# Fused attention and two expert stages: one expert tile moved beside the routing of the last tokens, and two units' low parts split on GpSimd

## The chip, the cores and the metric

One of the eight cores of one Trainium2 chip runs the program. The metric is the device time of one execution in microseconds (us), the median of repeated runs. Lower is better. A profiled execution gives the trace; its span is the time between its first and last instruction.

## The reference

```
attention: 4 batches x 8 heads, 576 positions, head size 64, block-causal mask (64 x 64 blocks), softmax
x  = rows of 2304 tokens x 512
x  = max(x@w1, x@w2, x@w3) @ w_out                 # 512 -> 768 -> 512, all tokens
do = (x @ w_skip) > 0                              # tokens that are computed at all
e  = argmax(x @ w_gate)  (8 experts);  g = softmax(x @ w_gate)[e]
out[token] = x[token] + do * g * (relu(x @ W1[e]) @ W2[e])     # 512 -> 1024 -> 512 per expert
```

Everything is float32. With the inputs drawn here the last stage keeps only a part of the tokens: 532 of 2304, with 0, 0, 153, 69, 60, 116, 17 and 117 of them for the eight experts.

## The kernel before, in words

Matrix products in float32 are made of three products of rounded halves: high x high, high x low, low x high. So each weight has a high part (a rounded copy) and a low part (the original minus the high part, made by one subtraction).

The program has three stages. Attention runs over 16 pairs of heads. The first MoE stage runs over six blocks of 384 tokens (`moe_block`, L1237 for TensorE, L953 for VectorE, L568 for GpSimd, L730 for ScalarE); a block has six steps `j` of three up-products, and then three down-products of 128 tokens each (`tt`). Beside block i the 128-token tiles of block i-1 are routed: VectorE makes nine dot products per tile (`dots`), picks the expert (`choose`, L899) and, with a prefix count from TensorE (`position`, L1198), a row in a list per expert (`file`, L915); GpSimd writes token number and gate to that row of `token_list` in DRAM by an indirect DMA (`scatter`, L557). The token tiles 15, 16 and 17 of the last block are routed at the end, their logits coming from TensorE (`turn`, `logits_of`).

Then VectorE works out tables (L1004 to L1050): how many 128-row tiles each expert needs, where each tile's list begins, which tile needs a new set of weights. The tables give `slots_ready` and `sets_ready`.

The third stage loops over those tiles (L1337 for TensorE). For tile i: SyncE loads the list's rows, GpSimd gathers the token rows into `xg` by an indirect DMA (`gather`, L593), TensorE transposes them, ScalarE and VectorE make high and low parts (`x_hi`, `x_lo`), and TensorE makes 12 groups of four matmuls with the expert's four weight units: units 0 and 1 are the two halves of the up-projection, units 2 and 3 those of the down-projection. VectorE adds the skip input (`yo`, L1101) and GpSimd scatters the result to `out` (L634). `hid` is the hidden layer, with its own high and low parts.

A set of weights is four units of 128 x 2048. `raw` holds two sets as loaded. ScalarE writes the high parts (`unit_hi`, L775) as soon as TensorE is done with the unit of the tile before. The low parts of units 0, 1 and 2 are VectorE's (`unit_lo`, L1058), that of unit 3 is GpSimd's (`split_last_unit`, L615).

Every engine runs its own list of instructions in order. GpSimd's for one tile is: gather of tile i+2, scatter of tile i's result, split of unit 3 for tile i+1, wait for the scatter's landing, copy of the next row numbers (`put_rows`, L620), and so on. Before the loop, the first set is loaded on a guess: the first expert that any of the token tiles up to then has chosen (`guess_first`, L938). If the guess holds (`tab_hit`), the load is used.

Of the kernel before, what the change touches and what calls it, by code (L numbers as in the profile page):

```python
# [11 lines left out]
F32 = mybir.dt.float32  # L12
F32R = mybir.dt.float32r
# [68 lines left out]
REGION = TOKENS  # L82

NTILE_MAX = (TOKENS - E) // P + E
NSLOT = NTILE_MAX + 2

UC = 2048


def build(nc, qT, kT, v_main, v_tail, wpack, w9, w9t, wexp, out):  # L90
# [3 lines left out]
    with ExitStack() as ctx:  # L94
# [24 lines left out]
        guess = sb("guess", [1, 1], F32)  # L119
        tab_guess = sb("tab_guess", [1, 1], I32)  # L120
        tab_hit = sb("tab_hit", [1, 1], I32)
# [61 lines left out]
        assert (4 + 4 + 4) * UC == 2 * WUNITS * WCOLS and 4 * UC <= DC * TOKENS  # L183
        wH = [sb(f"wH{u}", [P, 4, UC // 4], F32R, c) for u in range(4)]
        wL = [sb(f"wL{u}", [P, 4, UC // 4], F32R, c) for u in range(4)]
        raw = sb("raw", [P, 2, 4, UC], F32, c)
        gt = sb("gt", [1, E, NT], F32, c)
        slot_e = sb("slot_e", [1, NSLOT], F32, c)
        slot_start = sb("slot_start", [1, NSLOT], F32, c)
        slot_rel = sb("slot_rel", [1, NSLOT], F32, c)  # L190
        live = sb("live", [1, NSLOT], F32, c)
        new_set = sb("new_set", [1, NSLOT], F32, c)
        zero_slot = sb("zero_slot", [1, NSLOT], F32, c)
        tab_raw = sb("tab_raw", [1, NSLOT], I32, c)
        flip = sb("flip", [1, NSLOT], F32, c)
        set_odd = sb("set_odd", [1, NSLOT], F32, c)
        total = sb("total", [1, 1], F32, c)
        past = sb("past", [1, NSLOT, E], F32, c)
        past_tiles = sb("past_tiles", [1, NSLOT, E], F32, c)
        rows = sb("rows", [P, NSLOT, 2], I32, c)  # L200
        rows_get = sb("rows_get", [P, 2], I32, c)
        rows_put = sb("rows_put", [P, 2], I32, c)
        xg = sb("xg", [P, D], F32, c)
        x_keep = sb("x_keep", [P, 2, D], F32, c)
# [5 lines left out]
        yo = sb("yo", [P, D], F32, c)  # L210
# [69 lines left out]
        guess_in = sem("guess_in")  # L280
# [10 lines left out]
        ex_lo3 = sem("ex_lo3")  # L291
# [28 lines left out]
        def raw_set(u, sets):  # L320

            return raw[:, ds(sets % 2, 1), u, :].rearrange("p o n -> p (o n)")
# [34 lines left out]
        def _(sp):  # L357
# [64 lines left out]
            sp.wait_ge(xs_done, DC * NB)  # L422
# [15 lines left out]
            load_rows(0)  # L438
            hit = sp.value_load(tab_hit[0:1, 0:1], min_val=0, max_val=1)
            sp.wait_ge(guess_in, 16 * 4)  # L440

            with sp.If(hit):
                for u in range(4):
                    sp.sem_inc(raw_in[u], 16)  # L444
            with sp.Else():
                e0 = sp.value_load(tab_e[0:1, 0:1], min_val=0, max_val=E - 1)
                for u in range(4):
                    load_unit(e0, u, 1, raw_in[u])

            sp.wait_ge(put_set, 1)  # L450
            load_rows(1)
            sp.wait_ge(sets_ready, 1)
            n = sp.value_load(tab_n[0:1, 0:1], min_val=1, max_val=NTILE_MAX)
            with sp.Fori(0, n) as i:
                new = sp.value_load(tab_new[0:1, ds(i + 1, 1)], min_val=0, max_val=1)

                with sp.If(new):
                    e = sp.value_load(tab_e[0:1, ds(i + 1, 1)], min_val=0, max_val=E - 1)
                    sets = sp.value_load(tab_sets[0:1, ds(i, 1)], min_val=1, max_val=E)
                    prev = sp.value_load(tab_prev[0:1, ds(i + 1, 1)], min_val=0, max_val=NTILE_MAX)  # L460
                    loaded = known(sp, 16 * sets)
                    for u in range(4):

                        used = known(sp, 3 * prev + u + 1 if u < 3 else prev + 1)
                        sp.wait_ge(slots_ready, 1)
                        sp.wait_ge(ex_lo if u < 3 else ex_lo3, used)
                        sp.wait_ge(raw_in[u], loaded)
                        load_unit(e, u, sets + 1, raw_in[u])

                landed = known(sp, 16 * i + 32)  # L470
# [4 lines left out]
            rows_loaded = known(sp, 16 * n + 32)  # L475
# [5 lines left out]
        def _(pool):  # L481
# [20 lines left out]
            pool.iota(slot_row[:], pattern=[[P, NSLOT]], base=0, channel_multiplier=0,  # L502
# [49 lines left out]
            pool.iota(slot_iota[:], pattern=[[1, NSLOT], [0, E]], base=0, channel_multiplier=0,  # L552
# [15 lines left out]
            def moe_block(i, route=True, late=True):  # L568
                for j in range(F1C):
                    if late and j == 2:  # L570
                        scatter(TT * i - TT - 1, 2)
                    if route and j == 4:
                        scatter(TT * i - TT, 0)
                    pool.wait_ge(h_hi, F1C * i + j + 1)
# [3 lines left out]

            moe_block(0, route=False, late=False)
            moe_block(1, late=False)  # L580
            with pool.Fori(2, NB) as i:
                moe_block(i)
            for k in range(TT + 1):
                scatter(NT - TT - 1 + k, (k + TT - 1) % TT)
# [5 lines left out]
            pool.memset(xg[:], 0.0).then_inc(xg_zero, 1)  # L590
            n = pool.value_load(tab_n[0:1, 0:1], min_val=1, max_val=NTILE_MAX)

            def gather(i):  # L593

                loaded = known(pool, 16 * i + 16)
# [3 lines left out]
                if not (isinstance(i, int) and i == 0):  # L599

                    pool.wait_ge(tx_done, i)
                    pool.wait_ge(staged, i)
                pool.tensor_copy(rows_get[:], rows[:, ds(i, 1), :].rearrange("p o c -> p (o c)")).then_inc(get_set, 1)
                set_count = known(pool, i + 1)
# [3 lines left out]
                    out=xg[:], out_offset=None, in_=x_rows,  # L608
# [4 lines left out]
            def split_last_unit(i, sets):  # L613
                pool.wait_ge(ex_hi, 4 * i + 4)
                pool.tensor_tensor(wL[3][:].rearrange("p c n -> p (c n)"), raw_set(3, sets),  # L615
                                   f32(wH[3][:]).rearrange("p c n -> p (c n)"), ALU.subtract).then_inc(ex_lo3, 1)
# [4 lines left out]

            pool.wait_ge(sets_ready, 1)
            gather(0)
            put_rows(0)
            gather(1)
            split_last_unit(0, 1)
            with pool.Fori(0, n) as i:
                gather(i + 2)

                done = known(pool, i + 1)  # L630
                pool.wait_ge(slots_ready, 1)
                pool.wait_ge(put_set, done)
                pool.wait_ge(y_done, done)
                pool.indirect_dma_start(  # L634
                    out=out, out_offset=bass.IndirectOffsetOnAxis(ap=rows_put[:, 0:1], axis=0),
                    in_=yo[:], in_offset=None, bounds_check=TOKENS - 1, oob_is_err=False,
                ).then_inc(y_out, 16)
                sets = pool.value_load(tab_sets[0:1, ds(i + 1, 1)], min_val=1, max_val=E)
                new = pool.value_load(tab_new[0:1, ds(i + 1, 1)], min_val=0, max_val=1)
                with pool.If(new):  # L640
                    split_last_unit(i + 1, sets)
                with pool.Else():
                    pool.sem_inc(ex_lo3, 1)
# [12 lines left out]
        def _(act):  # L656
# [59 lines left out]
            def moe_up(i, route=True, nxt=True):  # L716
                for j in range(F1C):
# [687 lines left out]
```

## Time and profile before

| what | value |
| --- | --- |
| time of three runs, us | 640.82, 639.25, 640.29 (median 640.29) |
| time of the profiled execution, us | 638.95 |
| its span, us | 636.9 |
| TensorE busy, us (share of the span) | 580.7 (91%) |
| VectorE busy | 399.1 (63%) |
| GpSimd busy | 258.6 (41%) |
| ScalarE busy | 241.3 (38%) |

The engines are called PE (TensorE), DVE (VectorE), ACT (ScalarE), POOL (GpSimd) and SP (SyncE). Busy times are of the whole span; the change touches the last quarter of it, in which the shares are others. A line such as L1058 is a line of the kernel before.

### The profile page before, as it was taken

Reading aid. Unit: us, or ns where it says so; the run is one execution under the profiler, and the core shown is the slowest. Engines: PE = TensorE matmul, PEld = TensorE weight load, DVE = VectorE, ACT = ScalarE, POOL = GpSimd, SP = SyncE. Lnnn points to the kernel's source line nnn. Section 1 sums busy time; section 2 is a strip of 40 time slices with the busy share of each in tenths; the row PEclk is TensorE's granted clock in tenths of the full one; section 3 lists DMA queues with packets and bytes.
Section 4 is the critical chain, followed back from the end, with each engine's and each line's share of the span. In section 5 each row is a group of like instructions: output and inputs, shape, how many; then the busy total and the mean of one; then the engine's idle time right before and its main releaser. Section 6 shows DMA issues by size and latency. Waiting matters only on the chain.

```text
span 636.9 us, 11609 instructions
## 1 busy us (share of the span) xinstructions
PE 580.7 (91%) x3350; PEld 492.5 (77%) x3350; DVE 399.1 (63%) x1093; ACT 241.3 (38%) x593; POOL 258.6 (41%) x301
## 2 busy tenths in 40 slices
PE   3799999999997999999999999999999826999994
PEld 1566767667677898998999999999899714777773
DVE  3666666576674212587388388387488466489992
ACT  1657657566573112112112112112121224377661
POOL 2675665756653210122032022122032225177885
PEclk9999999999998999999999999999999967999997
DMA  5134243342420401000100100200205203988710
GB/s 154 44 107 137 80 132 110 101 139 80 128 75 1 160 0 67 35 0 35 66 1 35 66 0 0 99 0 0 100 0 224 108 34 131 343 316 331 287 45 17
DMA packets 42456, 60.33 MB, mean 95 GB/s; under 512 B 25709, under 2 KB 29933, under 8 KB 39232
## 3 DMA queue, kind: packets, MB, share of 16 engines
q1 hardware_dynamic: 40576, 57.60, 26.6%
q0 software_dynamic: 1856, 2.44, 1.3%
q8 instruction: 13, 0.21, 0.1%
q14 instruction: 11, 0.09, 0.0%
HBM read 50.36 MB, written 11.44 MB: 97 GB/s over the span
## 4 chain that ended last, share of the span: by engine, by line
PE 81%; issue 5%; DVE 5%; ACT 5%; DMA 3%; DVEq 1%; SPq 0%; POOL 0%; POOLq 0%; ACTq 0%
PE psS L1252 35%; PE psS L1115 9%; PE psT L1292 8%; PE psO L1145 7%; PE psT L1333 6%; PE psS L1333 6%; PE psT L1167 5%; PE psS L1292 4%; ACT prob L661 2%; DVE nmax L836 2%; ACT PT L677 1%; PE psS L1328 1%; PE psT L1322 1%; DMA qbd<-qT 1%; DMA token_list<-meta,row_idx 1%
## 5 line engine op out<-in xcount | busy, mean ns | idle before, releaser
L1252 PE MATMUL psS<-xsH,WH 128*128 128x384 f32 x432 | 146.5, 339 | 4.6 <-DVE xsL L887 3.2
L1252 PE MATMUL psS<-xsH,WL 128*128 128x384 f32 x432 | 145.2, 336 | 0.0
L1252 PE MATMUL psS<-xsL,WH 128*128 128x384 f32 x432 | 145.2, 336 | 0.0
L575 POOL TENSOR_TENSOR hL<-hmax,hH 128x384 fp32r<-128x384 f32 x36 | 43.8, 1217 | 207.6 <-ACT hH L724 207.6
L896 DVE SCALAR_TENSOR_TENSOR dot_junk<-xo,w9b 128x512 bf16<-128x512 f32 x135 | 104.9, 833 | 0.0
L1115 PE MATMUL psS<-kd,qbd 128*128 128x512 f32 (+7 forms) x320 | 92.6, 422 | 11.2 <-DMA qbd<-qT 8.8
L525 POOL TENSOR_SCALAR prob<-prob,rinv 128x576 f32<-128x576 f32 (+2 forms) x144 | 78.5, 563 | 47.7 <-DVE rinv L831 47.7
L836 DVE TENSOR_REDUCE nmax<-psS 128x1 f32<-128x576 f32 (+2 forms) x144 | 64.2, 485 | 48.2 <-PE psS L1115 46.5
L661 ACT ACTIVATE prob<-psS,nmax 128x576 f32<-128x576 f32 (+2 forms) x144 | 74.4, 533 | 44.1 <-DVE nmax L836 44.1
L1252 PEld LDWEIGHTS psS<-xsH,WH 128*128 128x128 f32 x432 | 81.6, 189 | 5.6 <-POOL WL L530 3.4
L1115 PEld LDWEIGHTS psS<-kd,qbd 128*128 128x128 f32 x320 | 54.3, 194 | 35.7 <-issue 25.4
L1252 PEld LDWEIGHTS psS<-xsL,WH 128*128 128x128 f32 x432 | 81.6, 189 | 0.2
L1252 PEld LDWEIGHTS psS<-xsH,WL 128*128 128x128 f32 x432 | 81.5, 189 | 0.0
L1167 PE MATMUL psT<-ident,prob 128*128 128x128 f32 x400 | 58.3, 277 | 9.5 <-ACT PT L677 7.5
L724 ACT ACTIVATE hH<-hmax 128x384 fp32r<-128x384 f32 x36 | 18.9, 526 | 123.3 <-DVE hmax L963 123.3
L1167 PEld LDWEIGHTS psT<-ident,prob 128*128 128x128 f32 x400 | 45.7, 141 | 22.5 <-issue 13.1
L957 DVE TENSOR_TENSOR m<-psS,m 128x384 f32<-128x384 f32 x36 | 19.9, 553 | 68.0 <-PE psS L1252 62.7
L1058 DVE TENSOR_TENSOR wL<-raw,wH 128x2048 fp32r<-128x2048 f32 x18 | 53.6, 2980 | 3.6 <-ACT wH L775 3.6
L775 ACT ACTIVATE wH<-raw 128x2048 fp32r (+1 forms) x24 | 45.4, 1911 | 18.6 <-SPq L444 8.2
L842 DVE COPY PT<-psT 128x512 f32<-128x512 f32 (+1 forms) x64 | 37.5, 586 | 16.3 <-PE psT L1167 16.3
L1145 PE MATMUL psO<-PT,vd 128*64 128x192 f32 (+4 forms) x512 | 46.9, 336 | 0.0
L963 DVE TENSOR_TENSOR hmax<-psS,m 128x384 f32<-128x384 f32 x36 | 20.1, 558 | 35.3 <-PE psS L1252 34.7
(153 smaller groups left out, 844.4 us busy)
## 6 DMA issues: line engine op xcount, KB each, us to landing
raw<-wexp SPq DMA_DIRECT2D x24, 1024.0 KB, 6.1
wst<-wpack SPq DMA_DIRECT2D x16, 384.0 KB, 4.2
kraw<-kT SPq DMA_DIRECT2D x16, 288.0 KB, 3.4
qbd<-qT SPq DMA_DIRECT2D x32, 144.0 KB, 3.6
out<-xo SPq DMA_DIRECT2D x18, 256.0 KB, 2.0
x_rows<-xo SPq DMA_DIRECT2D x18, 256.0 KB, 2.2
vd<-v_main SPq DMA_DIRECT2D x16, 256.0 KB, 3.0
w9b<-w SPq DMA_DIRECT2D x1, 2304.0 KB, 8.9
```

The costliest lines, as they stand in the source:

```text
L525: pool.tensor_scalar(cols, cols, rinv[t][:, k:k + 1], 1.0, ALU.mult, ALU.mult).then_inc(normed, 1)
L661: act.activation(p_tile(t, b), s_tile(t, g, b), ACT.Exp, bias=nmax[t][:, k:k + 1], scale=1.0, accum_out=sums[t][:, k:k + 1]).then_inc(exp_ ...
L775: act.activation(wH[u][:].rearrange("p c n -> p (c n)"), raw_set(u, sets), ACT.Copy).then_inc(ex_hi, 1)
L836: dve.tensor_reduce(nmax[t][:, k:k + 1], s_tile(t, g, b), AX.X, ALU.max, negate=True).then_inc(max_done, 1)
L896: dve.scalar_tensor_tensor(dot_junk[e % 2][:], xo[tt][:], 1.0, w9b[:, e, :], ALU.mult, ALU.mult, accum_out=logit[tt][:, e:e + 1]).then_inc ...
L1058: dve.tensor_tensor(wL[u][:].rearrange("p c n -> p (c n)"), raw_set(u, half), f32(wH[u][:]).rearrange("p c n -> p (c n)"), ALU.subtract).t ...
L1115: last = pe.matmul(psS[:, bank, col % 512:col % 512 + k1 - k0], left, kd[t][:, k0:k1], start=True, stop=True)
L1145: last = pe.matmul(psO[h * HD:(h + 1) * HD, bank, (b0 - first) * BLOCK:(end - first) * BLOCK], vd[t][:, h, c, :], PT[:, PSTEP * c + b0:PST ...
L1167: last = pe.transpose(psT[:, (t + u) % 2, col:col + P], prob[t][:, off:off + P], ident[:])
L1252: last = pe.matmul(psS[:, m, 0:TB], w_up(wb, m, kc, j), xb[:, kc, :], start=(kc == 0 and r == 0), stop=(kc == DC - 1 and r == 2))
L1292: last = pe.matmul(dst, hb[:, j, tt * P:(tt + 1) * P], w_down(wb, j), start=(j == 0 and r == 0), stop=(j == F1C - 1 and r == 2))
L1333: last = pe.matmul(dst, left[:, m, :], weights[:, m, :], start=(start and m == 0), stop=(stop and m == 3))
```

## The change

- While the last block of the first MoE stage runs, the count over the first 12 token tiles is taken, one step earlier than the old guess. The guessed expert's first list rows (at most 128, `rows_early`) are read, masked to those that were filed before (`early_rows`), and gathered. This early tile is tile 0.
- Tile 0's products are placed among the routing of token tiles 15, 16 and 17 on TensorE, and so are its high and low parts on ScalarE, VectorE and GpSimd. Its weights are the guessed set.
- The tables count what is left without the early tile's rows; the loop runs from tile 1.
- The low parts of units 2 and 3 are GpSimd's in every tile, of units 0 and 1 VectorE's.
- The prefix count of token tile 14 (`position(NT - TT - 1, 2)`) stands four steps later in TensorE's list; in the blocks, ScalarE copies `m0` before the gate sum.
- Buffers are laid out anew so that the early tile's weights and inputs lie on space that the last block has done with.

```diff
+T_EARLY = NT - 2 * TT
 # SyncE, before the last block's rows are stored
+            for tt in range(TT):
+                sp.wait_ge(scattered[tt], 16 * (T_EARLY // TT))
+            sp.dma_start(rows_early[:], token_list[ds(likely * REGION, P), :]).then_inc(early_in, 16)
+            sp.wait_ge(xs_done, DC * NB)
             for u in range(4):
-                load_unit(likely, u, 1, guess_in)
+                load_unit(likely, u, 1, raw_in[u])
...
 # GpSimd, last block and what follows it
+                    if last_block and j == 5:
+                        gather_early()
...
+            moe_block(NB - 1, last_block=True)
+            scatter(NT - TT - 1, 2)
+            split_low(0, 2, 1)
+            for tt in range(TT):
+                scatter(NT - TT + tt, tt)
+            split_low(0, 3, 1)
...
+            gather(1)
...
+            pool.wait_ge(y_done, 1)
+            put(idx_early)
+            for u in (2, 3):
+                split_if_new(1, u, new, 2)
+            pool.wait_ge(y_out, 16)
+            put_rows(1)
+            gather(2)
+            with pool.Fori(1, n) as i:
+                gather(i + 2)
...
+                split_if_new(i + 1, 2, new, sets)
...
+                put(rows_put)
+                split_if_new(i + 1, 3, new, sets)
...
 # ScalarE, last block
             moe_up(NB - 1, nxt=False)
+            act.wait_ge(up_done, F1C * NW * NB)
+            unit_hi(0, 1)
+            unit_hi(1, 1)
             evacuate_rows(NB - 1, 0)
             gate_sum(NT - TT - 1, 2)
+            x_hi(0, psO[:, 1, :])
             turn_rows(NT - TT, 0)
+            keep_x(0)
+            unit_hi(2, 1)
             evacuate_rows(NB - 1, 1)
             turn_rows(NT - TT + 1, 1)
             gate_sum(NT - TT, 0)
+            unit_hi(3, 1)
...
 # VectorE, after the last block
             T0 = NT - TT
+            unit_lo(0, 0, 1)
             file(T0 - 1, 2, NB - 2)
+            x_lo(0, psO[:, 1, :])
+            unit_lo(0, 1, 1)
             for tt in range(TT):
                 logits_in(T0 + tt, tt)
                 choose(T0 + tt, tt)
                 file(T0 + tt, tt, NB - 1)
+            relu(0, 0)
+            slot_tables()
+            relu(0, 1)
+            hidden_lo(0, 0)
+            set_tables()
+            hidden_lo(0, 1)
...
             with dve.Fori(1, n) as i:
                 relu(i, 0)
-                tile_unit_lo(i, half, 2)
                 relu(i, 1)
...
 # TensorE, behind the last block
+            up_hh(0, 0)
+            turn(T0 + 2, 2)
+            up_lh(0, 0)
+            position(T0 + 1, 1)
+            logits_of(T0 + 2, 2)
+            up_hl(0, 0)
+            up_hh(0, 1)
+            position(T0 + 2, 2)
+            up_lh(0, 1)
...
+            transpose_hidden(0, 0)
+            up_hl(0, 1)
+            down_hh(0, 0)
+            transpose_hidden(0, 1)
+            down_rest(0, 0)
+            down_hh(0, 1)
+            down_rest(0, 1)
+            transpose_x(1, psT[:, 0, :])
```

`split_low` is GpSimd's subtraction for one unit (the old `split_last_unit` for any unit), `split_if_new` calls it when the tile has a new set. `up_hh`, `up_lh`, `up_hl`, `down_hh` and `down_rest` are the same groups of matmuls as before, as functions.

## Rows read from the trace of the kernel before

**Rows 1.** Page: the chain that ended last by engine, and one group.

```profile
PE 81%; issue 5%; DVE 5%; ACT 5%; DMA 3%; DVEq 1%; SPq 0%; POOL 0%; POOLq 0%; ACTq 0%
...
L775 ACT ACTIVATE wH<-raw 128x2048 fp32r (+1 forms) x24 | 45.4, 1911 | 18.6 <-SPq L444 8.2
```

**Rows 2.** Busy by stretch: start:end, length, busy us (count) per engine, clock, DMA.

```profile
517.00:529.00 12.00, 0.03 (x1) 0.03 (x1) 8.04 (x29) 3.71 (x2) 4.09 (x5) 0.50 0.09 23
```

**Rows 3.** Chain of waits, 517 to 529: start us, us, what.

```profile
517.72 4.00 DMA token_list<-meta,row_idx
...
522.55 1.69 DMA rows<-token_list
...
525.51 3.41 DMA xg<-x_rows,rows_get
```

**Rows 4.** Timeline of TensorE: start, us, line, tile, count [idle before <-releaser].

```profile
530.85 2.07 PE L1333 MATMUL psS<-wH,xgH 128*128 128x512 f32 x4 [0.76 <-ACT xgH L779]
...
548.09 1.08 PE L1333 MATMUL psS<-wH,xgH 128*128 128x512 f32 x4
...
560.87 1.08 PE L1333 MATMUL psS<-wH,xgH 128*128 128x512 f32 x4
...
614.21 1.08 PE L1333 MATMUL psS<-wH,xgH 128*128 128x512 f32 x4
...
627.13 1.19 PE L1333 MATMUL psT<-wL,hidH 128*128 128x512 f32 x4
```

**Rows 5.** Timeline of GpSimd: one round of its loop, and two rows outside it.

```profile
558.41 0.87 POOL L620 COPY rows_put<-rows 128x2 int32 x1 [7.02 <-DMA out<-yo,rows_put]
...
587.36 0.18 POOL L603 COPY rows_get<-rows 128x2 int32 x1
588.44 2.59 POOL L607 DMA_INDIRECT xg<-x_rows,rows_get  x1 [0.90 <-POOL rows_get L603]
591.70 2.78 POOL L634 DMA_INDIRECT out<-yo,rows_put  x1 [0.67 <-issue]
594.49 4.66 POOL L615 TENSOR_TENSOR wL<-raw,wH 128x2048 fp32r<-128x2048 f32 x1
600.56 0.79 POOL L620 COPY rows_put<-rows 128x2 int32 x1 [1.41 <-DMA out<-yo,rows_put]
601.34 0.18 POOL L603 COPY rows_get<-rows 128x2 int32 x1
...
630.42 1.03 POOL L634 DMA_INDIRECT out<-yo,rows_put  x1 [1.16 <-DVE yo L1101]
```

**Rows 6.** Timeline of VectorE in the loop: two of its unit splits.

```profile
591.29 2.28 DVE L1058 TENSOR_TENSOR wL<-raw,wH 128x2048 fp32r<-128x2048 f32 x1
...
596.15 5.16 DVE L1058 TENSOR_TENSOR wL<-raw,wH 128x2048 fp32r<-128x2048 f32 x1
```

**Rows 7.** Timeline of VectorE and GpSimd: small operations beside GpSimd's.

```profile
482.08 1.01 POOL L575 TENSOR_TENSOR hL<-hmax,hH 128x384 fp32r<-128x384 f32 x1 [4.68 <-ACT hH L724]
...
482.43 0.68 DVE L921 TENSOR_TENSOR acc<-acc,onehot 128x8 bf16<-128x8 bf16 x1
...
520.09 0.61 DVE L1035 TENSOR_SCALAR live<-slot_row,total 1x27 f32<-1x27 f32 x1
520.15 0.52 POOL L590 MEMSET xg<- 128x512 f32 x1 [1.46 <-DVE tab_base L1031]
```

**Rows 8.** Timeline, 499 to 520: the last tokens' routing and the tables.

```profile
499.92 0.17 PE L1203 MATMUL psO<-onehot,upper 128*128 128x8 bf16 x1 [1.61 <-ACT xo L714]
...
505.69 0.17 DVE L994 COPY logit<-psS 128x9 f32<-128x9 f32 x1 [4.68 <-PE psS L1234]
...
506.69 0.29 DVE L911 TENSOR_SCALAR onehot<-iota_e,idxf,todo 128x8 bf16<-128x8 f32 x1
...
516.98 0.15 DVE L1007 COPY counts<-psO 1x8 f32<-1x8 f32 x1
...
519.92 0.17 DVE L1031 SCALAR_TENSOR_TENSOR tab_base<-slot_e,slot_rel 1x27 int32<-1x27 f32 x1
```

More of the change, by code:

```diff
@@ L180, in build @@
         c = ctx.enter_context(ExitStack())
-        assert (4 + 4 + 4) * UC == 2 * WUNITS * WCOLS and 4 * UC <= DC * TOKENS
+        assert 4 * UC + 2 * D <= WUNITS * WCOLS - F1C * D and 4 * UC + D <= DC * TOKENS
         wH = [sb(f"wH{u}", [P, 4, UC // 4], F32R, c) for u in range(4)]
[L185 to L204, printed above, removed]
         xgH = sb("xgH", [P, DC, P], F32R, c)
@@ L436, in load_rows, with load_next_set @@
                 sp.dma_start(rows[:, ds(i, 1), :].rearrange("p o c -> p (o c)"), token_list[ds(base, P), :]).then_inc(rows_in, 16)
[L438 to L454, printed above, removed]
+            def load_next_set(i):
                 new = sp.value_load(tab_new[0:1, ds(i + 1, 1)], min_val=0, max_val=1)
@@ L618, in put_rows, with split_if_new @@
             def put_rows(i):
                 pool.tensor_copy(rows_put[:], rows[:, ds(i, 1), :].rearrange("p o c -> p (o c)")).then_inc(put_set, 1)
-            pool.wait_ge(sets_ready, 1)
[L623 to L627, printed above, removed]
+            def split_if_new(i, u, new, sets):
+                with pool.If(new):
+                    split_low(i, u, sets)
+                with pool.Else():
+                    pool.sem_inc(ex_lo_pool, 1)
@@ new lines, in _ @@
+            new = act.value_load(tab_new[0:1, 1:2], min_val=0, max_val=1)
+            with act.If(new):
+                for u in range(2):
+                    act.wait_ge(g1_done, u + 1)
+                    unit_hi(u, 2)
+            x_hi(1, psT[:, 0, :])
+            keep_x(1)
+            with act.If(new):
+                for u in range(2, 4):
+                    act.wait_ge(g2_done, u - 1)
+                    unit_hi(u, 2)
+            with act.Else():
+                no_new_set(0)
+            with act.Fori(1, n) as i:
@@ new lines, in _ @@
+            transposes(NPAIR - 1, 1, 0)
+            transposes(NPAIR - 1, 1, 1)
+            pe.wait_ge(w_split, WUNITS)
+            moe_block(0, route=False)
+            moe_block(1, late=False)
+            with pe.Fori(2, NB - 1) as i:
+                moe_block(i)
+            moe_block(NB - 1, last_block=True)
+            T0 = NT - TT
+            up_hh(0, 0)
[4 more added lines that the diff above has]
+            up_hl(0, 0)
@@ new lines, in _ @@
+            up_hh(0, 1)
+            position(T0 + 2, 2)
+            up_lh(0, 1)
+            pe.wait_ge(acc_done, NT)
+            pe.matmul(psO[:, 0, E:2 * E], ones[:], acc[:], start=True, stop=True).then_inc(count_done, 1)
+            transpose_hidden(0, 0)
[6 more added lines that the diff above has]
+            transpose_x(1, psT[:, 0, :])
+            pe.wait_ge(slots_ready, 1)
```

470 lines of the change are left out of this document (271 added, 199 removed).

## The prediction, made before the changed kernel was run

> **What bounds the kernel now.** I read the chain of waits by engine first: 81% of it is TensorE [rows 1], so over most of the span only TensorE's own work counts. Then busy time by stretch: from 517 to 529 TensorE is busy for 0.03 of 12 us, at half clock [rows 2]. The chain names what fills that hole: the last scatter's landing, the read of the list rows, the gather of the token rows [rows 3]. Then the timeline of TensorE in the expert loop. Seven tiles run; the first begins at 530.85, the second at 548.09 (17.24 us: half clock, and a wait), the third at 560.87 (12.78, TensorE's own work), and the last at 614.21, its matmuls ending at 627.13 + 1.19 = 628.3 [rows 4], 14.1 after. So the loop starts at TensorE's pace and ends slower. GpSimd's timeline says why: a round of its loop lasts 601.34 - 587.36 = 13.98 us [rows 5].
>
> That round is the row to understand. VectorE and GpSimd shut each other out in some operations. A unit split on VectorE takes 2.28 us alone and 5.16 when it begins at 596.15 while GpSimd's split runs from 594.49 to 599.15: it ends 2.16 after that [rows 5, 6]. The other way round, GpSimd's scatter issue, 1.03 us alone, takes 2.78 when it meets the split of 591.29, and ends 0.91 after the split does [rows 5, 6]. Small operations are held as well: `acc`, 128 x 8, lasts 0.68 us and ends with GpSimd's `hL`; one of the table operations, 1 x 27, lasts 0.61 beside a memset [rows 7].
>
> **What is removed.** From the reference's inputs: the first expert that is chosen at all is number 2, with 153 tokens, 127 of them among the first 12 token tiles. The early tile takes 127, 26 are left, one tile instead of two. Six tiles remain for the loop, and the first needs no new weights. The old loop from its second tile on (548.09 to 628.3 = 80.2 us [rows 4]) thus stands against the new loop from its first.
>
> **When the new loop starts.** Its first gather hangs on the same chain of 12 us [rows 3]. Two things shift it.
>
> (a) The routing of tiles 15 to 17. Gained: the wait of 1.61 us for tile 14's one-hot, asked later now [rows 8]. Added on VectorE: two unit splits of 2.28 and one operation of about 0.7 us, 5.3 us, into an idle stretch of 4.68 [rows 6, 8]. ScalarE's four high parts (1.9 us each [rows 1]) lie beside the down-products; the third is done at about 504 (two from 495.1 to 498.9, then five copies of 0.5 to 0.6, then the third). GpSimd's split of unit 2 then follows its scatter of tile 14, which the VectorE split holds, at about 506.5, and shuts VectorE out until 511.1 (4.6 us [rows 5]). Tile 15's one-hot, at 506.69 before [rows 8], is at about 506.6 now. If it slips through, the held operation is `acc`, which nobody misses by more than 0.1 us; if not, TensorE waits for the one-hot with two thirds of a down-product behind it, and the chain ends 2.4 later. A toss: +1.2, ends -1.6 (nothing held, wait gone) and +2.4.
>
> (b) The tables. GpSimd's split of unit 3 stands behind the last scatter, whose issue before ran from 517.72 for a microsecond. So it shuts VectorE out from 518.7 to 523.3. The tables ran from 516.98 to 520.09 [rows 8]; now a `relu` (0.7) is ahead of them and two operations (0.17 each) are in them. At 518.7 about 2.0 us of them are left; they go on at 523.3 and end at 525.3. The list read, issued at 522.55 when the scatter had landed at 521.72 [rows 3], is issued at 526.1: +3.5. Ends: 0 (not held: tables done at 520.9, under cover of the landing) and +3.9.
>
> The early tile itself must be done by then. Its second `relu`, its hidden halves and the set tables (2.3 us) follow the tables, to 529.6, then two groups of four matmuls, some at half clock: 533.3 against the gather's 532.4. The transposes behind it are then short; no cost. The loop starts at 530.85 + 1.2 + 3.5 = 535.5.
>
> (c) The second gather. It waited for nothing before; now it stands on GpSimd behind the early tile's result: `y_done`, scatter, its landing, a copy. A scatter's landing took from 2.7 us to 8 (the copy at 558.41 waited 7.02 for one, beside weight loads [rows 5]). That puts the gathered rows at 9 to 14 us after the loop's start; TensorE wants them at 9.6. +1.5, ends 0 and +4.4.
>
> **The loop.** GpSimd gets a second split per new set. Its round without any holding: copies 0.4, gather issue 0.9 + 1.03, gap 0.65, split 4.6, gap 0.65, scatter issue 1.03, split 4.6: 13.9 us. VectorE's two splits, 4.4, shut it out except where they fall into its gaps (2.2 at most): 16.1 to 18.3. From the other side: the old round, 13.98, plus 4.6 and a gap of 0.5, minus the wait of 1.41 for the scatter's landing, which the second split covers, and minus 0 to 2.2 for the one VectorE split fewer: 15.5 to 17.7. I take 16.6, where both overlap. TensorE needs unit 3's low part for the last of a tile's twelve groups, 11.9 us into it (12.78 - 0.92), and unit 2's three groups and a transpose earlier, so it can't run ahead. The rounds begin when the second tile's rows are copied, 11.4 into the first loop tile; five follow (sets for five experts), and the last group of matmuls, 0.9. TensorE ends at 535.5 + 1.5 + 11.4 + 5 x 16.6 + 0.9 = 632.3, against 628.3: +4.0. Five rounds at either end, 15.5 and 18.3, make -5.5 and +8.5 on that.
>
> Here a rule of the Trainium skill bears on it (SBUF — State Buffer, section Who interferes with whom): a VectorE operation with two SBUF inputs and a GpSimd one that reads SBUF exclude each other for whole instructions, which the rows show; but it infers that such an operation doesn't stop GpSimd from writing DMA descriptors. By that the two issues in a round would cost 1.03 each, up to 3.3 less (1.56 + 1.75), and the sum would come out near -12. The 2.59 and 2.78 us [rows 5] say otherwise, and the row decides.
>
> **Costed at nothing.** The earlier count and the early rows' masking, about a microsecond each on VectorE, are hidden by its waits of 1 us before each `hmax`; without that cover 1 us each. The early gather's issue (1 us) stands ahead of GpSimd's last `hL`, which TensorE wants 1.2 later. SP's read of early rows precedes the weight loads, and these start earlier than before. ScalarE's swapped order: below 0.5. After the last matmul the old 8.6 us to the end (628.3 to 636.9) stay. TensorE's clock was 0.50 after idling [rows 2]; five or six us of waiting per second tile might bring that: 0 to +3, taken as 0.
>
> **Sum.** On the profiled execution (span 636.9, time 638.95) +4.0 gives 643; the median of the runs lies 1.3 above it, so 640.3 + 4.0 = 644.3.
>
> **Rivals.**
> 1. *The second split fits into the round.* Then tiles keep 12.8 to 14 and the 80.2 us stay: 535.5 + 80.2 + 1.5 = 617, -11: 629. For it: the four old tiles from 560.87 to 614.21 took 13.3 each, with a GpSimd split beside every one. Against: the old round was 13.98 already, with 1.41 us of free waiting in it. It decides if unheld rounds stay under 13. 0.16.
> 2. *Holding is milder.* The tables' one-partition operations aren't held (b = 0), (a) and (c) at 0, the round at 15.5: 530.85 + 11.4 + 77.5 + 0.9 = 620.7, -7.6: 633. For it: the old loop began at 12.78 and fell behind only later [rows 4]. Against: rows 7. 0.18.
> 3. *All of it bites*: one-hot held, late second gather, half clock in the waits: 4.0 + 1.2 + 2.9 + 3 = +11: 651. For it: the weight loads that slow the landing start about when that scatter is issued. Against: the toss in (a). 0.19.
> 4. *The tile isn't saved*: a guess of another expert, or more than one tile left over, and a tile more: 657. Against: the counts. 0.05.
>
> **How the numbers follow.** The forecast has 0.42, its own range 639 to 651. About 0.3% (2 us) is what a measurement can tell from no change. Faster by more: rival 1 and most of rival 2, 0.31. Within: the edge of the forecast's range and of rival 2, 0.10. Slower: 0.59. The range, 631 to 653, leaves out rival 1 and the far tail.
>
> **What would show it.** Right: GpSimd's splits back to back with VectorE's in the loop, rounds of 15.5 to 18, TensorE waiting for `wL` of units 2 and 3 by up to 6 us in some tiles; a table operation some 4 us long that ends with GpSimd's split of unit 3; the loop's first matmul at 533 to 538. Wrong: tiles of 13 us in the loop, or tables done before 522. The forecast falls if VectorE and GpSimd turn out to interleave, or if the list read isn't delayed.

## The result and the profile after

The changed kernel takes 651.6 us (652.10, 651.89, 648.94, 651.31) against 639.8 for the kernel before on the same chip (638.88 to 640.82): a ratio of 1.0176, 95% interval 1.0143 to 1.0209. It is slower by 11.8 us; forecast was slower by 4.0. The profiled execution took 652.1, its span is 650.3.

The page first: the chain that ended last, by engine, against [rows 1]. TensorE's share fell from 81 to 67%; "issue" doubled, GpSimd came in with 5%.

```profile
PE 67%; issue 11%; DVE 8%; POOL 5%; ACT 4%; DMA 3%; POOLq 1%; SPq 0%; DVEq 0%; ACTq 0%
```

Then what TensorE waited for from 500 us on (us in total, times, longest). The first four lines are four different places, and each is a place that the prediction named: GpSimd's low parts in the loop; the second `relu` of the early tile, behind the tables; the second gather; the one-hot of token tile 15.

```profile
PE psT L1423 <- POOL wL L620: 8.4, 5, 3.6
PE psS L1418 <- DVE hid L1102: 6.7, 2, 6.2
PE psT L1412 <- DMA raw<-x_rows,rows_get: 6.4, 1, 6.4
PE psO L1311 <- DVE onehot L980: 3.1, 1, 3.1
```

The timeline up to the list read, all engines, against [rows 8]. GpSimd's scatter of token tile 14 ends at 507.80, its split of unit 2 begins at 507.81, and VectorE's one-hot, at 507.85, is caught by it and lasts 4.55 us instead of 0.29. The scan of the tables is caught in the same way: 4.87 us for 8 numbers. The list read is issued at 532.00; it was 522.55 [rows 3]. Of that, 1.1 us are drift ahead of all this: the `place` of token tile 13, the VectorE operation that makes its row in the list, is at 495.65 here and at 494.57 before.

```profile
504.81 2.99 POOL L582 DMA_INDIRECT token_list<-meta,row_idx  x1 [5.77 <-DVE row_idx L1003]
507.81 4.55 POOL L620 TENSOR_TENSOR wL<-raw,wH 128x2048 fp32r<-128x2048 f32 x1
507.85 4.55 DVE L980 TENSOR_SCALAR onehot<-iota_e,idxf,todo 128x8 bf16<-128x8 f32 x1
512.46 0.19 PE L1311 MATMUL psO<-onehot,upper 128*128 128x8 bf16 x1 [3.06 <-DVE onehot L980]
...
521.66 0.17 DVE L987 TENSOR_TENSOR place<-psO,ebase 128x8 f32<-128x8 f32 x1 [0.35 <-PE psO L1312]
523.89 4.87 DVE L1115 TENSOR_TENSOR_SCAN ends<-zero_e,tiles 1x8 f32<-1x8 f32 x1
524.18 4.54 POOL L620 TENSOR_TENSOR wL<-raw,wH 128x2048 fp32r<-128x2048 f32 x1
531.05 0.18 DVE L1135 SCALAR_TENSOR_TENSOR tab_base<-slot_e,slot_first 1x28 int32<-1x28 f32 x1
532.00 4.70 SPq L461 DMA_DIRECT2D rows<-token_list  x2
```

The queues at the second gather: SyncE issues the loads of the second weight set at 540.07, GpSimd the scatter of the early tile's result (called the put below) at 541.54. GpSimd goes on at 549.08, 7.5 us after it, and only then issues the gather, which lands at 557.5.

```profile
535.51 1.06 POOL L651 DMA_INDIRECT raw<-x_rows,rows_get  x1 [0.92 <-POOL rows_get L647]
540.07 2.51 SPq L439 DMA_DIRECT2D raw<-wexp  x4
541.54 1.02 POOL L658 DMA_INDIRECT out<-yo,idx_early  x1 [4.97 <-DVE yo L1172]
549.08 0.18 POOL L665 COPY rows_put<-rows 128x2 int32<-128x2 int32 x1 [6.51 <-DMA out<-yo,idx_early]
550.34 1.04 POOL L651 DMA_INDIRECT raw<-x_rows,rows_get  x1 [0.92 <-POOL rows_get L647]
```

Busy time by stretch (start:end, length, busy us of PE, PEld, DVE, ACT, POOL, granted clock, DMA share, GB/s). In the first row, the wait for the one-hot and what follows, the clock is 0.66; in the second, the first loop tile, it is 0.84, and the DMA engines are full.

```profile
508.00:516.00 8.00, 4.94 (x21) 4.09 (x20) 6.39 (x20) 2.45 (x4) 5.35 (x2) 0.66 0.01 0
...
541.00:563.00 22.00, 15.12 (x61) 11.88 (x62) 8.55 (x8) 8.25 (x9) 4.59 (x5) 0.84 0.99 399
```

TensorE's timeline in the loop, against [rows 4]: the first loop tile begins at 541.15 and lasts 21.6 us, with the wait for the gather and two groups at half clock in it (2.05 here, 1.08 at full clock); the second begins at 562.78; the last matmuls end at 641.6. In between, 78.8 us for five tiles, 13.4 to 18.4 each, with waits for GpSimd's low part of unit 3.

```profile
541.15 1.19 PE L1423 MATMUL psS<-wH,xgH 128*128 128x512 f32 x4 [0.77 <-ACT xgH L815]
...
557.56 1.11 PE L1412 MATMUL psT<-ident,raw 128*128 128x128 f32 x4 [6.44 <-DMA raw<-x_rows,rows_get]
558.33 2.05 PE L1423 MATMUL psT<-wH,hidH 128*128 128x512 f32 x4
...
562.78 1.08 PE L1423 MATMUL psS<-wH,xgH 128*128 128x512 f32 x4
...
592.72 2.08 PE L1423 MATMUL psT<-wL,hidH 128*128 128x512 f32 x4 [3.56 <-POOL wL L620]
...
640.41 1.20 PE L1423 MATMUL psT<-wL,hidH 128*128 128x512 f32 x4 [0.39 <-POOL wL L620]
```

### The profile page after: what moved, and what is told of

Its sections match the earlier page's. It is cut to its first block, busy times and chain, and to the rows that moved or that the text cites. A ratio compares the mean times of both kernels' runs of the same rounds, so it can differ in the third digit from the quotient of the medians.

```text
span 650.3 us, 11498 instructions
## 1 busy us (share of the span) xinstructions
PE 589.0 (91%) x3350; PEld 499.1 (77%) x3350; DVE 397.5 (61%) x1098; ACT 242.2 (37%) x593; POOL 278.5 (43%) x306
## 4 chain that ended last, share of the span: by engine, by line
PE 67%; issue 11%; DVE 8%; POOL 5%; ACT 4%; DMA 3%; POOLq 1%; SPq 0%; DVEq 0%; ACTq 0%
PE psS L1360 34%; PE psS L1223 8%; PE psO L1253 7%; PE psT L1402 7%; PE psT L1275 5%; PE psS L1402 3%; POOL wL L620 3%; ACT prob L714 2%; DVE nmax L905 2%; DMA out<-yo,rows_put 1%; ACT PT L730 1%; DVE dot_junk L965 1%; DMA raw<-x_rows,rows_get 1%; PE psT L1423 1%; POOL rows_put L665 1%
## 5 line engine op out<-in xcount | busy, mean ns | idle before, releaser
L1223 PE MATMUL psS<-kd,qbd 128*128 128x512 f32 (+7 forms) x320 | 92.4, 421 | 11.4 <-DMA qbd<-qT 8.9
L620 POOL TENSOR_TENSOR wL<-raw,wH 128x2048 fp32r<-128x2048 f32 x12 | 57.6, 4800 | 1.4 <-issue 1.2
L1050 DVE TENSOR_TENSOR hmax<-psS,m 128x384 f32<-128x384 f32 x36 | 20.1, 558 | 35.8 <-PE psS L1360 34.5
```

The costliest lines, as they stand in the source:

```text
L620: pool.tensor_tensor(wL[u][:].rearrange("p c n -> p (c n)"), raw_set(u, sets), f32(wH[u][:]).rearrange("p c n -> p (c n)"), ALU.subtract). ...
L1223: last = pe.matmul(psS[:, bank, col % 512:col % 512 + k1 - k0], left, kd[t][:, k0:k1], start=True, stop=True)
```

## The experiments

Every kernel below is the changed kernel with one edit or several. Where a split moves between engines, the semaphore that counts the low parts of units 2 and 3 is made two, one for each unit, so that either engine can count. The table has what each gave; "against before" is the median against that of the kernel before on the same chip, and the stretches are from the profiled execution's TensorE timeline, us. Between these executions the `place` of token tile 13, which no edit touches, lies at 493.9 to 497.2, so a difference of 2 us between two starts of the first loop tile can be drift alone.

| kernel | time | against before (95% interval of the ratio) | first loop tile at | it lasts | tiles 2 to 6 |
| --- | --- | --- | --- | --- | --- |
| changed | 651.6 | +11.8 (1.0143 to 1.0209) | 541.15 | 21.6 | 78.8 |
| E1 loop's unit 2 on VectorE | 646.0 | +5.6 (1.0062 to 1.0112) | 542.69 | 21.6 | 73.4 |
| E2 second gather first | 644.8 | +4.4 (1.0048 to 1.0094) | 538.65 | 13.7 | 80.7 |
| E3 both early splits on VectorE | 645.0 | +4.7 (1.0061 to 1.0127) | 534.69 | 20.5 | 79.1 |
| E4 = E1 + E2 + E3 | 626.1 | -14.3 (0.9746 to 0.9801) | 534.86 | 13.4 | 68.5 |
| E5 early unit 2 alone | 649.3 | +9.0 (1.0116 to 1.0177) | 536.15 | 23.8 | 78.0 |
| E6 early unit 3 alone | 644.9 | +4.6 (1.0058 to 1.0135) | 535.56 | 16.5 | 80.2 |
| E7 wait filled | 650.1 | +9.8 (1.0139 to 1.0212) | 538.01 | 22.7 | 78.1 |
| E8 = E4, splits in gaps | 628.2 | -12.1 (0.9786 to 0.9834) | 529.52 | 20.1 | 68.5 |
| E9 weights behind the put | 657.0 | one run | 541.53 | 24.6 | 80.3 |
| E10 = E8, set tables first | 630.7 | -9.8 (0.9749 to 0.9874) | 531.70 | 15.1 | 73.9 |
| E11 = E2 + E3 | 638.3 | -2.2 (0.9950 to 0.9986) | 532.22 | 12.9 | 80.5 |
| E12 = E1 + E2 | 634.0 | -6.5 (0.9845 to 0.9913) | | | |
| E13 = E1 + E3 | 639.3 | -0.7 (0.9971 to 1.0014) | 534.18 | 21.4 | 73.5 |

E12's line is that of four executions, 632.1 to 634.3; its profiled one took 641.9, so its trace isn't read here. E9 ran once.

**E1.** In the loop, unit 2 back on VectorE:

```diff
-            for u in (2, 3):
-                split_if_new(1, u, new, 2)
+            split_if_new(1, 3, new, 2)
-                split_if_new(i + 1, 2, new, sets)      # GpSimd
                 relu(i, 0)
+                tile_unit_lo(i, half, 2)               # VectorE
                 relu(i, 1)
```

> The changed kernel (651.6) with one part undone: in the loop unit 2's low part is again VectorE's, between the two relus of its own tile; the early tile's two splits stay on GpSimd. Theory, GpSimd's round: the second split of 4.6 us in every round, held by VectorE's splits (5.8 us then), makes TensorE wait for wL (3.56 and 3.52 us in the two worst tiles) and sets the 13.4 to 18.4 us of a tile; without it tiles 2 to 6 go back from 78.8 to about 68 us, so 641 (638 to 644) and no wait of TensorE for wL over 0.5 us. Rival, transfers: the tiles are long because weight loads and gathers come late; then the time moves by under 3 us (648 to 652) and the waits only change their name.

Not what was expected: 6.2 us, not 10.6. Tiles 3 to 6 went back to 12.8 to 14.1 us and no wait for GpSimd's `wL` is left. But the second loop tile took 18.8: there the splits of the two engines began 0.11 us apart (called the collision below), VectorE's lasted 6.64 and ended 2.15 behind GpSimd's, the second `relu` came late and TensorE waited 3.73 us. Timeline of E1:

```profile
567.71 4.60 POOL L620 TENSOR_TENSOR wL<-raw,wH 128x2048 fp32r<-128x2048 f32 x1
567.82 6.64 DVE L1086 TENSOR_TENSOR wL<-raw,wH 128x2048 fp32r<-128x2048 f32 x1
575.12 1.11 PE L1419 MATMUL psS<-ident,hid 128*128 128x128 f32 x4 [3.73 <-DVE hid L1101]
```

**E2.** The order of GpSimd's queue:

```diff
+            gather(2)
             pool.wait_ge(y_out, 16)
             put_rows(1)
-            gather(2)
```

> The changed kernel with the second loop tile's gather issued before GpSimd waits for the landing of the early tile's rows, nothing else. Theory, the queue order: the 6.44 us that TensorE waits in the first loop tile are the landing of the put (7.5 us) in front of the gather; the gather then issues near 543 instead of 550.3, TensorE's wait falls to 0 to 1 us and its two products behind the wait run at 1.1 us instead of 2.05 and 1.84: 644 (642.5 to 646). Rival, a busy DMA: the gather itself lands 7 us after its issue beside the weight loads as the put does, and the round of GpSimd gives back the rest: 648 to 650.

As the queue theory had it: the gather issues at 541.18, TensorE's wait for it is gone, and the first loop tile lasts 13.7 us. The loop's five tiles stay at 80.7.

```profile
541.18 1.04 POOL L651 DMA_INDIRECT raw<-x_rows,rows_get  x1 [0.92 <-POOL rows_get L647]
```

**E3.** Early splits off GpSimd:

```diff
-            split_low(0, 2, 1)     # GpSimd
-            split_low(0, 3, 1)
             set_tables()
+            unit_lo(0, 2, 1)       # VectorE
             hidden_lo(0, 1)
+            unit_lo(0, 3, 1)
```

> The changed kernel with the early tile's two splits taken from GpSimd and put on VectorE behind the tables (unit 2's ahead of the second hidden half's low part, unit 3's behind it). Theory, exclusion: the one-hot of token tile 15 (4.55 us) and the scan of the tables (4.87 us) are long only because GpSimd's split runs in that time; they fall to about 0.15 us, the list read issues at about 524.5 instead of 532.0, and the first loop tile starts at 535 to 537 instead of 541.15 (the early tile's own products now end later against the gather): 646 (644 to 648). Rival: the two operations are held by something else (a semaphore, a DMA): they stay over 2 us and the time stays at 650 to 653 or grows by the 4.6 us that VectorE takes over.

Exclusion holds: the scan is down to 0.16 us (below), the list read issues at 522.56 and the first loop tile starts at 534.69, all a little earlier than expected. The time is 645.0: the first loop tile still lasts 20.5 us, with 5.7 of waiting for the second gather's rows. The scan begins 0.69 us into the issue of GpSimd's last scatter here, as it does in the changed kernel, so it was the split that held it there and not that issue.

```profile
518.37 0.97 POOL L582 DMA_INDIRECT token_list<-meta,row_idx  x1 [1.92 <-DVE row_idx L1002]
519.06 0.16 DVE L1114 TENSOR_TENSOR_SCAN ends<-zero_e,tiles 1x8 f32<-1x8 f32 x1
```

**E4.** The three edits together.

> The three edits together: unit 2 in the loop on VectorE, the second gather ahead of the wait for the put, the early tile's splits on VectorE behind the tables. Theory, three separate losses: they add, 651.6 - 10.5 - 7.5 - 5.5 = 628 (625 to 633), under the kernel before (639.8). Rival, one chain: the same microseconds are saved by whichever edit comes first and the loop gives the rest back: 636 to 642.

They add, and more: 626.1, which beats the kernel before by 14.3 us. Alone they gave 6.2 + 7.4 + 7.1 = 20.7 (each against its own runs of before); together they give 26.1. The 5.4 beyond the sum is about the size of E1's collision, which E4 does not have: its second loop tile takes 12.8, where E1's took 18.8. TensorE's tiles are the old ones (68.5 us for five, against 628.3 - 560.87 = 67.4 [rows 4]) at clock 1.00. Windows of the first loop tile and of the other five:

```profile
535.00:548.00 13.00, 12.61 (x59) 9.73 (x60) 7.03 (x8) 7.41 (x8) 2.43 (x5) 1.00 1.01 406
548.00:617.00 69.00, 66.44 (x303) 49.66 (x301) 59.99 (x44) 43.83 (x38) 54.57 (x27) 1.00 0.61 239
```

**E5 and E6** move one early split each, as in E3.

> The changed kernel with only the early tile's unit 2 split moved from GpSimd to VectorE, behind the tables; unit 3's stays on GpSimd. Theory, exclusion, split by split: the one-hot of token tile 15 falls from 4.55 to about 0.3 us, TensorE's wait of 3.06 us for it goes, the scan of the tables stays near 4.9 us; the place of token tile 17 comes 4 to 4.5 us earlier and the first loop tile 3 to 4.5 us earlier: 647.5 (646 to 649.5). Rival, the two holds share one slack: the time gains nothing with one alone (650 to 653).

> The changed kernel with only the early tile's unit 3 split moved to VectorE, behind the tables; unit 2's stays on GpSimd. Theory: the scan falls from 4.87 to about 0.2 us and the way from the place of token tile 17 to the list read from 10.3 to about 6; the one-hot of token tile 15 stays at 4.5 us; the first loop tile comes 2.5 to 4 us earlier (VectorE's split of 2.3 us now beside the gather's issue takes a part back): 648.5 (647 to 650). With the run that moves only unit 2 it sums to what both together gave, 6.6 us. Rival as there: nothing with one alone.

Split by split the exclusion is as expected: in E5 the one-hot is 0.29 us and the scan 4.87, in E6 the one-hot 4.55 and the scan 0.16. The sums are not: E5 gives 2.8 us, E6 7.2, as much as both (7.1). In both the first loop tile starts earlier, by 5.0 and 5.6 us (1.2 of the latter is drift); then E5 gives 2.2 of it back in that tile (TensorE waits 7.9 us for the gathered rows), and E6 gains 5.1 more there: its put is issued at 533.30, 2.3 us ahead of that tile's start instead of 0.4 behind it as in the changed kernel, and just ahead of the weights at 533.39. It lands in 6.7 us, where E3's, 3.4 behind the weights, took 8.5. Timelines of E5 and of E6:

```profile
507.85 0.29 DVE L980 TENSOR_SCALAR onehot<-iota_e,idxf,todo 128x8 bf16<-128x8 f32 x1
518.41 4.87 DVE L1115 TENSOR_TENSOR_SCAN ends<-zero_e,tiles 1x8 f32<-1x8 f32 x1
```

```profile
506.69 4.55 DVE L980 TENSOR_SCALAR onehot<-iota_e,idxf,todo 128x8 bf16<-128x8 f32 x1
521.93 0.16 DVE L1115 TENSOR_TENSOR_SCAN ends<-zero_e,tiles 1x8 f32<-1x8 f32 x1
533.30 1.01 POOL L657 DMA_INDIRECT out<-yo,idx_early  x1 [0.87 <-DVE yo L1172]
533.39 2.57 SPq L439 DMA_DIRECT2D raw<-wexp  x4
540.01 0.18 POOL L664 COPY rows_put<-rows 128x2 int32<-128x2 int32 x1 [5.70 <-DMA out<-yo,idx_early]
```

**E7.** Work for TensorE in the wait for the one-hot:

```diff
                                 logits_of(NT - TT + 1, 1)
+                                pe.wait_ge(xg_lo, 1)
+                                for _ in range(3):
+                                    product(psO[:, 1, :], xgH, wH[0], start=True, stop=True)
                                 position(NT - TT, 0)
```

> The changed kernel with 12 products into a bank that nobody reads put in front of the position of token tile 15, so that TensorE works through the 3.06 us in which it waits for the held one-hot. Theory, clock: the products behind the wait run at 0.39 us instead of 0.63, the four of xgH and wH at 1.1 instead of 1.91, so the place of token tile 17 comes 1.5 to 2.5 us earlier and the time falls to about 649.7 (648.5 to 650.5); the granted clock of the stretch rises to 1. Rival, the clock costs nothing there since the chain goes through VectorE and GpSimd: no change (651 to 653).

The granted clock of 508 to 516 rises from 0.66 to 1.00, and from the one-hot's start to the place of token tile 17 it takes 519.81 - 508.20 = 11.6 us instead of 521.66 - 507.85 = 13.8. So half clock cost 2.2 us on that chain. At the end nothing is to be told from no change (650.1; the intervals against before are nearly the same): the first loop tile lasts 22.7 instead of 21.6.

```profile
508.00:516.00 8.00, 7.73 (x43) 6.12 (x42) 6.78 (x21) 2.92 (x6) 5.77 (x3) 1.00 0.04 14
```

**E8.** E4, with unit 2's split in two halves in VectorE's waits of the routing and unit 3's ahead of the set tables:

```diff
                 choose(T0 + tt, tt)
+                if tt < 2:
+                    half_lo(2, tt)
                 file(T0 + tt, tt, NB - 1)
...
             hidden_lo(0, 0)
-            set_tables()
-            unit_lo(0, 2, 1)
-            hidden_lo(0, 1)
             unit_lo(0, 3, 1)
+            hidden_lo(0, 1)
+            set_tables()
```

> The run with all three edits (626.1), with the early tile's splits in other places of VectorE's queue: unit 2's in two halves in its waits behind the choice of token tiles 15 and 16 (1.32 and 1.70 us there, a half 1.15), unit 3's between the two hidden halves' low parts, ahead of the set tables, while the list is read. Theory, exclusion: rows_get (2.27) and the gather's issue (2.77) of the first loop tile fall to 0.2 and 1.05 us and TensorE's wait of 2.84 us for wL goes; the first loop tile starts 2.5 to 3.5 us earlier: 623 (621.5 to 625). Rival, transfers: the second gather, 8.5 us beside the weight loads there, is then waited for and takes it back: 625.5 to 627.

The first loop tile starts 5.3 us earlier than in E4 (0.8 of it drift), and then takes 6.7 longer, so 628.2, past what both theory and rival expected: the rival's kind of loss, by another transfer. The set tables release the weight loads: these go out 5.80 to 5.82 us behind the tables' last operation in the changed kernel, E1, E3, E4, E8, E10 and E13. Here that is at 532.82, 2.2 later than in E4, and ScalarE waits for them. It shows something else too: the put, 2 us ahead of the weights here, has landed 3.6 us after its issue.

```profile
527.57 2.27 DVE L1084 TENSOR_TENSOR wL<-raw,wH 128x2048 fp32r<-128x2048 f32 x1
528.01 2.77 POOL L649 DMA_INDIRECT raw<-x_rows,rows_get  x1 [0.93 <-POOL rows_get L645]
```

That is E4's gather issue, beside VectorE's split of 527.57 to 529.84; in E8, with no split beside it, it takes 1.06. E8:

```profile
525.32 1.06 POOL L649 DMA_INDIRECT raw<-x_rows,rows_get  x1 [0.93 <-POOL rows_get L645]
530.86 1.02 POOL L656 DMA_INDIRECT out<-yo,idx_early  x1 [4.47 <-DVE yo L1178]
534.44 0.18 POOL L663 COPY rows_put<-rows 128x2 int32<-128x2 int32 x1 [0.42 <-DMA out<-yo,idx_early]
537.83 1.91 ACT L807 ACTIVATE wH<-raw 128x2048 fp32r x1 [7.92 <-DMA raw<-wexp]
```

**E9.** The second set's loads wait for the put (one run):

```diff
             load_rows(2)
+            sp.wait_ge(y_out, 16)
             with sp.Fori(1, n) as i:
```

> The changed kernel with the loads of the second weight set held until the early tile's rows have landed. Theory: the put takes 7.5 us from issue to landing because four weight loads were issued 1.5 us ahead of it; with none ahead it lands within 3.6 us (as in the run with the splits in the gaps, where the put went 2 us ahead of the loads), the second gather issues near 546 instead of 550.3 and TensorE's wait for it falls by 3 us or more; ScalarE then waits for the later weights instead, so the time hardly moves (649 to 653). Rival: the put's landing is slow by itself (128 scattered rows): 7 us or more again.

The put lands in 4.6 us (541.92 to 546.53), not in 3.6 but not in 7.5 either, and the gather behind it is no longer waited for. The time grew more than expected: the loads go out at 549.80, and TensorE waits 9.7 us for ScalarE behind them.

```profile
541.92 1.02 POOL L659 DMA_INDIRECT out<-yo,idx_early  x1 [4.95 <-DVE yo L1173]
546.53 0.18 POOL L666 COPY rows_put<-rows 128x2 int32<-128x2 int32 x1 [3.58 <-DMA out<-yo,idx_early]
```

**E10.** E8 with `set_tables()` ahead of `hidden_lo(0, 1)` and unit 3's split:

> The run with unit 2's halves in the gaps (628.2), but the set tables ahead of unit 3's split, as in the run with all three edits. There ScalarE waited 7.92 us in the first loop tile for the second weight set, whose loads went out 2.2 us later than with all three edits (532.8 against 530.6). Theory, the second set's loads bound the first loop tile: they go out at about 529.7, the first loop tile starts near 532 (the gather's issue is held by unit 3's split again) and takes 13 to 15 us instead of 20.1: 624 (622.5 to 626). Rival: the gather held makes up for it: 626 to 628.

A miss, and an unsteady one: 624.9, 629.8, 631.5, 632.8. The first loop tile does as expected (531.70, 15.1 us). In the profiled execution the second lasts 19.4, by E1's collision: VectorE's split began at 550.37, 0.26 ahead of GpSimd's and while GpSimd was still issuing its put (549.58 to 550.60), and lasted 7.00. In E4 VectorE's split began just ahead of the put, held it until 555.01, and so was over before GpSimd's split began. First E10, then E4:

```profile
550.37 7.00 DVE L1084 TENSOR_TENSOR wL<-raw,wH 128x2048 fp32r<-128x2048 f32 x1
550.63 4.58 POOL L620 TENSOR_TENSOR wL<-raw,wH 128x2048 fp32r<-128x2048 f32 x1
```

```profile
551.83 2.28 DVE L1084 TENSOR_TENSOR wL<-raw,wH 128x2048 fp32r<-128x2048 f32 x1
552.30 2.71 POOL L656 DMA_INDIRECT out<-yo,rows_put  x1 [1.04 <-issue]
```

**E11, E12, E13** each put one part of the change back into E4.

> The run with all three edits (626.1), with the loop's unit 2 split put back on GpSimd: the price of that part of the change alone, in a loop that nothing else disturbs. Theory, GpSimd's round: tiles 2 to 6 take 78 to 80 us instead of 68.5, TensorE waits about 8 to 10 us in all for GpSimd's wL: 636.5 (635 to 639). Rival, the loop's loss came from the late second gather: tiles 2 to 6 stay under 71 us and the time under 629.

> The run with all three edits (626.1), with the early tile's two splits put back on GpSimd where the change has them: the price of that part alone. Theory, exclusion plus what follows from it (one-hot held 4.5 us and half clock behind TensorE's wait, scan held 4.9 us): the first loop tile starts 5 to 7 us later and the loop is as long as with all three edits: 631.5 (630 to 634). Rival: as in the change with both moved, some of it is given back at the second gather, in either direction: under 629 or over 635.

> The run with all three edits (626.1), with the second gather put back behind the wait for the early tile's rows: the price of that order alone. With it the three parts are each priced beside the other two: the loop's split 12.2 and the early tile's splits 8.2 are measured, the changed kernel is 25.5 over this base. Theory, the landing in front of the gather: the put lands 6.5 to 8.5 us after its issue beside the weight loads, the gather issues 6 to 7 us later and TensorE waits 5 to 6.5 us in the first loop tile; tile 2 then begins with GpSimd's split beside VectorE's, as in the run with only the loop edit (18.8 us instead of 12.8), so 636 (632 to 639). Rival, the gather's own landing of 8.5 us is what counts: under 630.

E11 is 12.1 us over E4, all of it in tiles 2 to 6 (80.5 against 68.5), where TensorE waits for GpSimd. E12 is 7.8 over E4, at the long end of what was expected. E13 is 13.6 over, just past it, its ten times spread from 637.0 to 642.6: the first loop tile loses 8.0, and the second 6.2 by the same collision as in E1 (VectorE's split 6.52 us long). E11's waits, then two rows of E13:

```profile
PE psT L1424 <- POOL wL L620: 9.4, 4, 3.5
```

```profile
550.04 1.11 PE L1413 MATMUL psT<-ident,raw 128*128 128x128 f32 x4 [4.39 <-DMA raw<-x_rows,rows_get]
559.12 6.52 DVE L1084 TENSOR_TENSOR wL<-raw,wH 128x2048 fp32r<-128x2048 f32 x1
```

## Why the prediction was off

The direction and the mechanism were right: VectorE and GpSimd exclude each other in the operations that the prediction named, and every cost named was there. The size was off by 7.8 us. The way from the changed kernel over E2 and E11 to E4 prices the prediction's terms one after the other, with no collision in the second loop tile on it (each number from the medians against before: 11.8, 4.4, -2.2, -14.3). By the intervals a measured term is good to some 2 to 3 us.

| term | forecast | measured |
| --- | --- | --- |
| a loop tile less, without any of the costs (535.5 - 1.2 - 3.5 - 548.09) | -17.3 | -14.3 (E4) |
| (a) + (b), the early splits on GpSimd | +4.7 | +6.6 (E2 to E11) |
| (c), the second gather | +1.5 | +7.4 (changed to E2) |
| the loop's second split (11.4 + 5 x 16.6 + 0.9 - 12.8 = 82.5, less 67.4) | +15.1 | +12.1 (E11 to E4) |
| sum | +4.0 | +11.8 |

The terms depend on the order in which they are taken back. By other pairs of kernels that differ in one edit, (c) comes to 6.9 to 13.6, the early splits to 6.3 to 7.8 and the loop's second split to 5.4 to 12.1; the far values of (c) and the low ones of the loop's split have a kernel with the collision in them (E1 and E13). In every order (c) is over the 4.4 that was its far end.

**(c) is the step that failed.** I put the gathered rows at 9 to 14 us after the loop's start, TensorE wanting them at 9.6, and took 1.5. They came at 557.56 - 541.15 = 16.4. The put landed in 7.5 us, near the far end of the 2.7 to 8 that I had allowed, and the gather behind it took 7.2 from issue to landing, against the 3.4 of [rows 3], from a stretch in which the DMA engines were busy for 0.09 [rows 2]. Both stood beside weight loads that fill the DMA engines (0.99 of 541 to 563). Ahead of the loads in E8, the same put had landed 3.6 us after its issue. How much of the 7.5 is due to the loads is not shown: in E9, with none ahead of it, it still took 4.6. On top, the two groups behind TensorE's wait of 6.4 ran at half clock (2.05 and 1.84 for 1.08 each), 1.7 us that I had taken as 0.

**(a)** The toss went to the held side: the one-hot began 0.04 us after GpSimd's split. My price for that end was 2.4; from before to after, the place of token tile 17 moved by about 4.4 us of the chain's own (516.2 to 521.7, less 1.1 of drift). Half clock behind the wait, 2.2 by E7, accounts for the difference.

**(b)** came as computed: from the place of token tile 17 to the list read 10.3 us, before 6.4, so +4.0 for a forecast of +3.5. The held operation is the scan, a one-partition operation, as [rows 7] had hinted.

**The early tile's own end** was put at no cost, with two groups of matmuls behind its second `relu`. There are five of them, three near half clock, and they end at 539.95. So the transposes of the first loop tile's rows come at 539.78, by an estimate 0.9 us after the rows had landed (issue at 535.51, 3.4 to land as in [rows 3]). With (a) and (b) that makes up the 9.2 us, besides the drift, by which the first loop tile starts later than before; its start had been put at 533 to 538 and was 541.15.

```profile
539.78 0.60 PE L1412 MATMUL psT<-ident,raw 128*128 128x128 f32 x4
```

**The loop** was sized 3 us too high: tiles 2 to 6 took 78.8 us, where 5 x 16.6 is 83. The rounds of GpSimd were 15.1 to 17.5 (the last 13.0), about as computed, but the first tile after the late gather found GpSimd ahead and took 13.4.

**The tile less** gave 3 us less. A part of that is that someone must do the early splits: in E4 they stand on VectorE and hold the first gather's issue (2.77), and E8, without that, starts its loop 4.5 us earlier besides the drift, and loses it to the weight loads. No run prices the rest.

So it was rival 3, all of it bites: one-hot held, late second gather, half clock in the waits. Its time was 651, the measured one is 651.6; that they meet so closely is luck, since the loop, 3.0 too high in it, and the tile less, 3.0 too low, cancel. Its chance of 0.19 was too low, since only the one-hot was a toss. The weight loads went ahead of the put by 1.5 us in the changed kernel and by 1.9 to 3.6 in E3, E4, E5, E11 and E13, and the row of 7.02 us for a landing beside such loads was in my hands [rows 5]; I took a price near the lower end. And behind TensorE's waits of 3.06, 6.16, 6.44, 3.56 and 3.52 us in the changed kernel matmuls ran near half clock (behind that of 3.52 us the second and third group, 1.65 and 1.91 us for 1.08).

The rule of the Trainium skill that I weighed (SBUF — State Buffer, Who interferes with whom) is borne out in its first half by the splits: VectorE's ended 2.15 to 2.16 us behind GpSimd's in E1, E10 and E13. Its inference that such a VectorE operation leaves GpSimd's DMA descriptors alone does not carry over to the issue of a gather: 2.77 us beside a split in E4, 1.06 without one in E8. In this kernel that issue also reads row numbers (`rows_get`), and no run shows whether the reading or the writing of descriptors is held.

What stays open: why the put took 4.6 us in E9 with no weight load ahead of it and 3.6 in E8, where the loop's last put took 3.0 (643.75 to 646.71 in the changed kernel); and what half clock costs in the end time, which E7 could not tell.

## What to carry to other kernels

When work goes to an engine that excludes another, price it by what it catches there, not by its own time: 4.6 us on GpSimd made one operation of 0.29 us and one of 0.16 into 4.55 and 4.87, both on the path. A wait for a landing that stands in front of a gather in the same queue is to be priced with the landing beside the largest loads that can meet it, and so is the gather. Where three losses hang on one chain, take them back together before judging the idea: here each alone left the kernel slower than before, and all three made it 14.3 us faster.

## What I had not expected of the hardware

- A one-partition scan of 8 numbers and a 128 x 8 operation with one tensor input are held for the whole of a GpSimd subtraction that began within 0.3 us of them, on either side by the profile: the scan began 0.29 us ahead of it (523.89 and 524.18), the one-hot 0.04 behind. Not every operation is held: in the kernel before, `hidL`, which reads one of its two inputs from `psS` (in PSUM), took its usual 0.69 us at 595.54, inside GpSimd's split of 594.49 to 599.15 [rows 5].
- Two splits that begin within 0.3 us of each other cost VectorE 6.5 to 7.0 us in place of 2.28 (E1, E10, E13) and GpSimd nothing (4.58 to 4.61). In E10 VectorE's began first; GpSimd was issuing its put then, and whether that decided it is not shown.
- The same put of 128 rows lands in 3.6 us with 4 MB of weight loads issued 2 us behind it (E8), in 6.7 to 8.3 with them within 0.2 us of it (E6, E7, E10), and in 7.3 to 9.3 with them 1.0 to 3.6 ahead (the changed kernel, E1 to E5, E11, E13).
